# Output product of a fused kernel: eight of twelve token tiles as four pairs of a 2 by 2 block product with seven block products

## The diff under test

Tiles 0 to 3 are computed as before. Tiles 4 to 11 become four pairs. In a pair the left side is a 2 by 2 block matrix (2 tiles of 128 tokens by 2 halves of 512 features), and the right side WC is 2 by 2 as well (2 halves of 512 features by 2 halves of 256 columns). Instead of eight block products there are seven, by sums of blocks:

- the right side's four sums (W_T1 to W_T4, 512 x 256 each, as rounded part and rest) are made once by VectorE and ScalarE, around the last two sets and the first tiles: eight additions or subtractions, four roundings and four rests;
- for each pair, VectorE makes four sums of blocks of AB (SF), ScalarE rounds seven blocks into SIDE in four instructions, and VectorE makes their rests in four;
- each of the seven block products is 12 matmuls of 256 columns (4 feature blocks, three terms), 84 in a pair, where two tiles had 48 matmuls of 512 columns;
- the seven products accumulate in four half banks, some of which are copied between products (ScalarE, into MID), and VectorE, ScalarE and GpSimd add them into OS;
- the last tile is stored in two halves.

The rounded tiles of the first four tiles lie in other buffers than before (XT and TX). The diff, cut to its core:

```diff
-            ABS = [ph("ABS0", [P, 2, NF2, P], F32R)]
+            SIDE = [None, ph("SIDE1", [P, 2, 7, 4, P], F32R)]
             OS = ph("OS", [P, 2, DM], F32)
-            ph("GAP_SW", [P, 4, P], F32)
-            ABS.append(ph("ABS1", [P, 2, NF2, P], F32R))
+            ph("GAP_TX", [P, 8 * P], F32)
+            SIDE[0] = ph("SIDE0", [P, 2, 7, 4, P], F32R)
+            SF = ph("SF", [P, 4, 4, P], F32)
+        with ExitStack() as phase:
+            ph("GAP_TO_SW", [P, 232, P], F32)
+            WSUM = ph("WSUM", [P, 3, 4, 2 * P], F32)
...
+            for p in range(PLAIN, PAIRS):
+                for i in range(2):
+                    n = 2 * p + i
+                    if i == 0:
+                        sp.wait_ge(first_out, p - PLAIN + 1)
+                        sp.wait_ge(part_added, 3 * (p - PLAIN) + 2)
+                    else:
+                        sp.wait_ge(last_added, 2 * (p - PLAIN + 1))
+                        if p == PAIRS - 1:
+                            sp.dma_start(rows[n // NT, n % NT][:, DM // 2:], OS[:, 1, DM // 2:]).then_inc(st_out[1], 16)
+                        sp.wait_ge(part_added, 3 * (p - PLAIN + 1))
+                    if p == PAIRS - 1 and i == 1:
+                        sp.dma_start(rows[n // NT, n % NT][:, 0:DM // 2], OS[:, 1, 0:DM // 2]).then_inc(st_out[1], 16)
+                    else:
+                        sp.dma_start(rows[n // NT, n % NT], OS[:, i, :]).then_inc(st_out[i], 16)
+            sp.wait_ge(st_out[0], 16 * PAIRS)
+            sp.wait_ge(st_out[1], 16 * (PAIRS + 1))
...
+        def w_sum_place(i, e):
+            at = 2 * QT + MH if i == W_T3 else (0, 1, None, 2)[i] * MH
+            return XT[:, e].rearrange("p (k n) -> p k n", k=KT)[:, :, at:at + MH]
+        def w_block(e, row, col):
+            return WC[:, e, 4 * row:4 * row + 4, col * MH:(col + 1) * MH]
+        SPARE = RAWF[:, 0].rearrange("p (k x) n -> p k (x n)", x=2)
+        def w_whole(i):
+            return SPARE if i == W_T1 else WSUM[:, i - 1]
...
+        Y11, Y12, Z1, Z2, Z3, Z4, Y22 = range(7)
+        SIDE_GROUPS = (slice(Y11, Y12 + 1), slice(Z1, Z2 + 1), slice(Z3, Z4 + 1), slice(Y22, Y22 + 1))
...
+        def ab_part(p, x, half):
+            return AB[:, 4 * half:4 * half + 4, (2 * p + x) * P:(2 * p + x + 1) * P]
+        def side_source(p, g):
+            if g == 0:
+                return AB[:, :, 2 * p * P:(2 * p + 1) * P]
+            if g == 3:
+                return ab_part(p, 1, 1)
+            return SF[:, 2 * (g - 1):2 * g].rearrange("p x k n -> p (x k) n")
+        def side_place(p, g, e):
+            return SIDE[p % 2][:, e, SIDE_GROUPS[g]].rearrange("p x k n -> p (x k) n")
...
+            def part_product(p, which, moving, o, begin, end):
+                terms = [(ae, we, j) for ae, we in ((0, 0), (1, 0), (0, 1)) for j in range(4)]
+                for i, (ae, we, j) in enumerate(terms):
+                    last = mm(o, SIDE[p % 2][:, ae, which, j, :], moving(we)[:, j, :], begin and i == 0, end and i == len(terms) - 1)
+                last.then_inc(part, 1)
+            def result_pair(p):
+                b = pair_banks(p)
+                if p == PLAIN:
+                    pe.wait_ge(combined, OPS_SET * SETS)
+                    pe.wait_ge(mid_copied, 3 * SETS)
+                elif p == PLAIN + 1:
+                    pe.wait_ge(res_copied, 2 * PLAIN)
+                else:
+                    pe.wait_ge(part_added, 3 * (p - PLAIN - 1))
+                    pe.wait_ge(first_out, p - PLAIN - 1)
+                pe.wait_ge(side_lo, 4 * (p - PLAIN) + 1)
+                part_product(p, Y11, lambda e: w_block(e, 0, 0), b[:, 0], True, False)
+                pe.wait_ge(side_lo, 4 * (p - PLAIN) + 2)
+                if p == PLAIN:
+                    pe.wait_ge(w_sum_lo, 4)
+                part_product(p, Z2, lambda e: w_sum_place(W_T2, e), b[:, 1], True, True)
+                part_product(p, Z1, lambda e: w_sum_place(W_T1, e), b[:, 2], True, False)
+                pe.wait_ge(side_lo, 4 * (p - PLAIN) + 3)
+                part_product(p, Z3, lambda e: w_sum_place(W_T3, e), b[:, 3], True, False)
+                pe.wait_ge(part_copied, 3 * (p - PLAIN) + 1)
+                part_product(p, Y12, lambda e: w_block(e, 1, 0), b[:, 0], False, True)
+                pe.wait_ge(part_copied, 3 * (p - PLAIN) + 2)
+                part_product(p, Z4, lambda e: w_block(e, 1, 1), b[:, 2], False, True)
+                pe.wait_ge(side_lo, 4 * (p - PLAIN) + 4)
+                pe.wait_ge(part_copied, 3 * (p - PLAIN) + 3)
+                part_product(p, Y22, lambda e: w_sum_place(W_T4, e), b[:, 3], False, True)
...
             for f in range(NF2):
                 products(f, 0)
                 products(f, 1)
-            for t in range(TILES):
+            for t in range(2 * PLAIN):
                 result_tile(t)
+            for p in range(PLAIN, PAIRS):
+                result_pair(p)
...
+            def weight_sum_hi(i):
+                act.wait_ge(w_sum, W_READY[i])
+                act.wait_ge(seven, 7 * SETS if i == W_T3 else 7 * (SETS - 1))
+                nc.scalar.copy(w_sum_place(i, 0), w_whole(i)).then_inc(w_sum_hi, 1)
...
+            def side_part_hi(p, g):
+                if g == 0:
+                    act.wait_ge(combined, OPS_SET * (SETS - 1 if p < PAIRS // 2 else SETS))
+                    if p == PLAIN:
+                        act.wait_ge(seven, 7 * SETS)
+                        act.wait_ge(w_sum_lo, 4)
+                    elif p == PLAIN + 1:
+                        act.wait_ge(res_ready, 2 * PLAIN)
+                    else:
+                        act.wait_ge(part, 7 * (p - PLAIN - 1))
+                else:
+                    act.wait_ge(side_sum, 4 * (p - PLAIN) + SIDE_READY[g])
+                nc.scalar.copy(side_place(p, g, 0), side_source(p, g)).then_inc(side_hi, 1)
+            def part_copy(p, bank_, to, after):
+                act.wait_ge(part, 7 * (p - PLAIN) + after)
+                if p == PLAIN:
+                    act.wait_ge(mid_added, 2 * SETS)
+                    act.wait_ge(combined, OPS_SET * SETS)
+                else:
+                    if to == 0:
+                        act.wait_ge(part_added, 3 * (p - PLAIN))
+                    act.wait_ge(last_added, 2 * (p - PLAIN))
+                nc.scalar.copy(MID[:, to, 0:MH], pair_banks(p)[:, bank_]).then_inc(part_copied, 1)
+            def first_copy(p):
+                act.wait_ge(part, 7 * (p - PLAIN) + 5)
+                act.wait_ge(st_out[0], 16 * p)
+                nc.scalar.copy(OS[:, 0, 0:MH], pair_banks(p)[:, 0]).then_inc(first_out, 1)
...
+                    weight_sum_hi(W_T1)
                     middle(f, 1, 0, 0, 1, 3, 1)
+                    middle(f, 1, 2, 1, 3, 5, 0)
                     tile_hi(0)
-                    middle(f, 1, 2, 1, 3, 5, 0)
                     middle(f, 1, 3, 2, 4, 0, 2)
+                    weight_sum_hi(W_T2)
                 else:
                     middles(f, 1)
             tile_hi(1)
-            for t in range(TILES):
-                result(t)
-                if t + 2 < TILES:
-                    tile_hi(t + 2)
+            weight_sum_hi(W_T3)
+            weight_sum_hi(W_T4)
+            result(0)
+            tile_hi(2)
+            side_part_hi(PLAIN, 0)
+            result(1)
+            tile_hi(3)
+            side_part_hi(PLAIN, 1)
+            side_part_hi(PLAIN, 2)
+            result(2)
+            side_part_hi(PLAIN, 3)
+            result(3)
+            for p in range(PLAIN, PAIRS):
+                more = p + 1 < PAIRS
+                part_copy(p, 0, 0, 1)
+                if more:
+                    side_part_hi(p + 1, 0)
+                part_copy(p, 2, 1, 3)
+                if more:
+                    side_part_hi(p + 1, 1)
+                part_copy(p, 3, 2, 4)
+                if more:
+                    side_part_hi(p + 1, 2)
+                first_copy(p)
+                if more:
+                    side_part_hi(p + 1, 3)
...
+            def weight_whole(i, row, col, at):
+                dve.wait_ge(fc_free, NF2)
+                if i == W_T1:
+                    dve.wait_ge(w12_lo, 3 * (NF2 - 1))
+                else:
+                    dve.wait_ge(seven, 14 * (NF2 - 1))
+                if at > 0:
+                    dve.wait_ge(w_sum, at)
+                nc.vector.tensor_tensor(w_whole(i), w_block(0, row, col).bitcast(F32), w_block(1, row, col).bitcast(F32),
+                                        ALU.add).then_inc(w_sum, 1)
+            def weight_sum(to, x, y, op, at):
+                dve.wait_ge(w_sum, at)
+                nc.vector.tensor_tensor(w_whole(to), w_whole(x), w_whole(y), op).then_inc(w_sum, 1)
+            def weight_sum_lo(i, count):
+                dve.wait_ge(w_sum_hi, count)
+                nc.vector.tensor_tensor(w_sum_place(i, 1), w_whole(i), w_sum_place(i, 0).bitcast(F32), ALU.subtract).then_inc(w_sum_lo, 1)
+            def side_sums(p):
```

(135 more changed lines are left out.)

## What the kernel has to compute

```python
def _moe2_ref(x, w1, w2, w3, w_out):          # x is 1536 x 512
    a = x @ w1                                 # w1, w2: 512 x 1024
    b = x @ w2
    h = a * b @ w3                             # w3: 1024 x 1024
    return (h @ w_out).astype(np.float32)      # w_out: 1024 x 512
```

## Baseline

| what | before |
|---|---|
| device time, median of 3 runs | 743.94 us (743.61 to 744.69) |
| the profiled execution's own time | 744.19 us |
| span of the profile | 742.3 us |
| mean granted TensorE clock | 0.992 |
| busy TensorE / VectorE / ScalarE / GpSimd | 98% / 67% / 57% / 46% |
| chain of work that ended last | 93% TensorE, 3% VectorE, 1% ScalarE |
| output stage, the 288 matmuls with WC | 673.7 to 739.2 us of the span |
| VectorE busy in 676 to 710 us | 8.03 us of 34 |
| ScalarE busy in 676 to 710 us | 9.20 us of 34 |
| GpSimd busy in 676 to 710 us | 0.00 us of 34 |

### Its profile

The page is one execution under the profiler, slowest core; times in us unless marked ns, Lnnn a source line. Parts: engine busy times, 40 slices in busy tenths (PEclk is TensorE's granted clock), DMA queues, the critical chain, the costliest instruction groups (busy, mean ns, idle before and its releaser), DMA issues.

```text
span 742.3 us, 12862 instructions
## 1 busy us (share of the span) xinstructions
PE 728.7 (98%) x4913; PEld 599.8 (81%) x4913; DVE 498.7 (67%) x815; ACT 421.9 (57%) x750; POOL 343.3 (46%) x258
## 2 busy tenths in 40 slices
PE   7899999999999999999999999999999999999998
PEld 5567777777767788888888888878789999998886
DVE  6888888888855577677776777775876465543211
ACT  4366766667646888877767677764343322323221
POOL 5068787787875647642222224440204666451000
PEclk9799999999999999999999999999999999999999
DMA  8235546546321352000000033003110011000111
GB/s 166 64 91 137 139 120 152 147 112 163 94 54 39 116 158 71 1 0 1 1 2 0 1 113 110 5 28 89 55 30 28 30 30 54 4 1 21 51 43 57
DMA packets 66877, 47.77 MB, mean 64 GB/s; under 512 B 30528, under 2 KB 59136, under 8 KB 66816
## 3 DMA queue, kind: packets, MB, share of 16 engines
q1 hardware_dynamic: 66816, 46.95, 23.2%
HBM read 28.35 MB, written 3.15 MB: 42 GB/s over the span
## 4 chain that ended last, share of the span: by engine, by line
PE 93%; DVE 3%; ACT 1%; issue 1%; DMA 0%; POOL 0%; SPq 0%; DVEq 0%; ACTq 0%
PE psum L1158 91%; PE psum L1163 1%; DVE psum L1687 1%; PE psum L690 1%; DVE OPS L1622 1%; DMA RAWQK<-in_k 0%; DVE MROW L1687 0%; ACT P L1465 0%; DVE psum L1655 0%; PE psum L1236 0%; DVE YS L886 0%; DVE TX L897 0%; POOL G L558 0%; DVE psum L1662 0%; DVE psum L1668 0%
## 5 line engine op out<-in xcount | busy, mean ns | idle before, releaser
L558 POOL TENSOR_TENSOR G<-TT,G 128x512 fp32r<-128x512 f32 x47 | 61.0, 1299 | 150.1 <-ACT G L437 150.1
L1852 POOL TENSOR_TENSOR PSUMS<-PSUMS,P 128x768 f32<-128x768 f32 x64 | 108.1, 1690 | 17.0 <-ACT P L1465 9.1
L1465 ACT ACTIVATE P<-psum 128x768 f32<-128x768 f32 x96 | 76.3, 809 | 46.3 <-PE psum L1158 46.0
L1687 DVE TENSOR_REDUCE psum<-psum 128x1 f32<-128x768 f32 x90 | 86.3, 959 | 19.5 <-PE psum L1158 18.5
L1158 PE MATMUL psum<-G,WSPLIT 128*128 128x512 f32 x360 | 86.8, 390 | 0.2 <-POOL G L558 0.2
L1158 PE MATMUL psum<-XT,WSPLIT 128*128 128x512 f32 x360 | 86.5, 389 | 0.0
L485 DVE SCALAR_TENSOR_TENSOR HH<-UU,ABSB,psum 128x512 f32<-128x512 f32 x48 | 35.9, 748 | 69.1 <-ACT TT L415 69.0
L1158 PEld LDWEIGHTS psum<-G,WSPLIT 128*128 128x128 f32 x360 | 67.3, 188 | 15.1 <-POOL G L558 0.9
L1158 PEld LDWEIGHTS psum<-XT,WSPLIT 128*128 128x128 f32 x360 | 67.6, 188 | 14.0
L1158 PE MATMUL psum<-P,V 128*32 128x194 f32 x1536 | 76.0, 332 | 0.1
L1158 PE MATMUL psum<-XT,SW 128*128 128x384 f32 x384 | 71.7, 334 | 0.0
(11 more groups left out here) (137 smaller groups left out, 1422.6 us busy)
## 6 DMA issues: line engine op xcount, KB each, us to landing
W3R<-in_moe_w SPq DMA_DIRECT2D x8, 512.0 KB, 3.6
RAWF<-in_moe_w SPq DMA_DIRECT2D x16, 256.0 KB, 3.3
RAWQK<-in_q SPq DMA_DIRECT2D x16, 192.0 KB, 3.2
RAWQK<-in_k SPq DMA_DIRECT2D x16, 192.0 KB, 3.8
BQS<-OPS SPq DMA_DIRECT2D x16, 192.0 KB, 2.8
OPS<-OPS SPq DMA_DIRECT2D x16, 192.0 KB, 3.1
V<-in_v SPq DMA_DIRECT2D x16, 192.0 KB, 2.7
XT<-XH SPq DMA_DIRECT2D x64, 48.0 KB, 2.0
```

Source lines behind the costliest of these rows:

```text
L558: nc.gpsimd.tensor_tensor(G[:, n % 2, 1, :], TT[:, n % 4, :], G[:, n % 2, 0, :].bitcast(F32), ALU.subtract).then_inc(g_lo, 1)
L1465: nc.scalar.activation(P32[:, (2 * u + n) % 4, :, 0:QS].rearrange("p (x y) n -> p x y n", x=2), score_banks(u, n).rearrange("p x (y n) -> ...
L1687: nc.vector.tensor_reduce(rows[:, n:n + 1], maxima_banks(u, n), AX.XY, ALU.max).then_inc(sm_free, 1)
L1852: nc.gpsimd.tensor_tensor(total, P32[:, (2 * u) % 4, :, 0:QS] if n == 1 else total, P32[:, (2 * u + n) % 4, :, 0:QS], ALU.add).then_inc(p_ ...
```

## Expected

The prediction took TensorE, whose matmuls run without a gap, to bound the output stage. Its terms, -3.4 + 0.4 + 0.3 - 0.3 = -3.0 us, gave 740.9 us, range 739.8 to 743.8.

## On the chip

About level: a run takes 0.28% less time than it did.

The changed kernel takes 742.00 us (median of 8 runs, 741.43 to 743.05) where the kernel before takes 744.05 us beside it: a ratio of 0.9972 with a 95% interval of 0.9963 to 0.9982, so 2 us or 0.28% faster. The prediction was 740.9 us.

What follows compares the result with a forecast made beforehand.

Steps and rivals of the forecast that it cites:

- The price of a matmul of 256 columns: Output stage on TensorE: 336 matmuls at 0.120 us, 40.2 us, replace 192 of 512 columns, 43.6 us; 3.4 us gained.
- 0.4 us added because the weight load might not quite hide: Pairs on TensorE: a weight load before each matmul, about 0.115 us, must hide under 0.12 us; 0.4 us allowed.
- Slower, if the load sets the pace at 0.14 us: Strongest rival, pairs on TensorE: 336 matmuls take 47.0 us, kernel 747.4 us; break-even 0.130 us; slower overall 0.14.
- VectorE falling behind inside each pair: Weaker rival: VectorE, forecast at 8.3 of 10.1 us, falls behind, some 1 us a pair; slower overall 0.14.
- 0.3 us for the weight sums ahead of tile 3: Plain tiles: the weight sums make VectorE's list long before tile 3; 0.3 us allowed.
- 0.3 us less at the end: Tail: an addition of 256 columns, about 0.42 us, replaces the 0.58 us copy, with a smaller store; 0.3 us less.

## Review

### Why the prediction was right in its direction and short by a microsecond

The forecast was 3.0 us less (743.94 to 740.9 us); measured was 2.0 us less (744.05 to 742.00 us), faster and inside the range.

The main cause of the gain is that TensorE, which works without a gap and sets the end, has less to stream: eight tiles of 5.44 us became four pairs of 10.08 us, 3.2 us less. With two of the four pairs put back to plain tiles, the stretch from the first tile to the end grew by 1.57 us, 0.8 us a pair. The main cause of the microsecond that is missing is that TensorE waits 2.0 us in the four tiles that the change doesn't touch. With nothing but two neighbouring instructions swapped on ScalarE and two on VectorE, the waits went and the kernel took 739.53 us.

Point by point, as the prediction had it:

- *The price of a matmul of 256 columns, 0.120 us, from a line through 384 and 512 columns: 3.4 us gained.* The price was right, 0.1200 us. The gain was 3.2 us, since a plain tile is 24 x 0.2267 = 5.44 us and eight of them are 43.5 us (the forecast took 43.6, as its 0.227 held the end of the last matmul), while four pairs are 40.3 (forecast 40.2).
- *0.4 us added because the weight load might not quite hide.* It hides: nothing was lost. But the margin is thin. With the moving tiles cut to 192 and to 128 columns the spacing was 0.1117 us in both, which is the pace of the loads: 16 of them at the start of the kernel before follow each other at 0.111 us. By the Trainium skill, page "TensorE: Matmul & The Clock Gate", section "LDWEIGHTS (loading the stationary operand)", a load takes its columns divided by 1.2 in ns, 107 ns for 128. The spacing agrees with it within 5%. A single load is recorded longer, 188 ns with 128 columns and 110 ns with 32, but the 78 ns between them are 0.81 ns a column, nearly the rule's 0.83. The 0.4 us was not needed; it made up, by luck, for 0.4 of the 1.7 us that the forecast left out at the waits below.
- *Slower, if the load sets the pace at 0.14 us.* That did not happen. No row of the kernel before gives the 0.14 us; the floor measured 0.1117 us, a fifth lower. Had it been above 0.130 us, the matmuls would have lost time.
- *VectorE falling behind inside each pair.* It did not: the forecast was 8.3 us of work in 10.1 us, measured 8.19 us busy in 10.09, and the pairs follow each other at 10.08 to 10.09 us.
- *0.3 us for the weight sums ahead of tile 3.* This is the step that failed: it measured 2.0 us, at tiles 1, 2, 3 and the first pair (0.38, 0.81, 0.69 and 0.12 us). The mechanism was seen, VectorE's list growing long there, and its size was taken from the amount of work. The work fits: with both swaps, VectorE is busy for 20.06 of the 21.80 us of the four tiles and TensorE waits for nothing. What the amount did not show were two delays in the last set. The change moved one of ScalarE's copies ahead of the rounding of tile 0, so VectorE idles for 1.85 us; and two of VectorE's instructions there overlap GpSimd's additions and take 2.04 and 2.05 us instead of 1.22. With the swap on ScalarE alone the kernel took 739.79 us, with the one on VectorE alone 739.84 us, with GpSimd's additions of the last two sets cut to one column (their result left out) 739.92 us. Either swap is enough, and the cut leaves 0.2 us of wait, because the tiles had some slack and only the delays together used it up.
- *How it reached tiles 2 and 3.* ScalarE works in program order: it waited 4.53 us for the fourth weight sum before it copied tile 0's result and rounded tile 2, and 3.64 us for that sum's rest before it copied tile 1's result and rounded tile 3. With the last set as in the changed kernel and only this later order put right, on ScalarE and on VectorE, the waits at tiles 2 and 3 went, the one at tile 1 stayed, and the kernel took 740.69 us.
- *0.3 us less at the end.* It measured 0.4 us. With the last tile stored in one transfer again, the end grew by 0.29 us, so of the two causes that the forecast named, a shorter last addition and a smaller last store, the store is most of it.

The sum by what the traces show is -3.2 + 0 + 2.0 - 0.4 = -1.6 us from the first plain tile to the end. The medians say 2.05 us, with an interval of 1.3 to 2.8 us that holds both. Where the 0.4 us between them lies is not shown; ahead of the output stage TensorE does the same in both kernels, and when it gets there differs by more than that from one execution to the next.

### What to carry to other kernels

When a change trades matmuls for additions, price the matmuls by their columns, but read the lists of the helper engines in order: add up for each what stands between two deadlines, with the gaps, and not only the busy share of the stage. Work that is to be prepared "once, beside the rest" arrives where the engines change from one stage to the next, and there the order of two neighbouring instructions was worth 2 us, as much as the whole change brought. Before going to smaller tiles, look for the floor of the weight load: from 256 columns (0.120 us) to 128 (0.1117 us) half of the columns saves 7% of the time.

### What the runs showed of the hardware

- With 128x128 float32r weights loaded for every matmul, the spacing is 0.2267 us at 512 columns, 0.173 at 384, 0.120 at 256 and 0.1117 at both 192 and 128. From 256 upwards it is a line of 0.0533 us per 128 columns plus 0.0133 us; below some 236 columns, where that line meets 0.1117 us, the floor sets the pace (an estimate from these spacings). With weights of 32 columns the attention's matmuls of 194 columns go at 0.038 us, so the floor belongs to the wide weights.
- A VectorE addition of two SBUF operands, 128x1024 elements, takes 1.22 us alone and 1.92 to 2.05 us beside a GpSimd addition, which itself goes from 1.0 to between 1.6 and 1.9 us. With GpSimd's additions cut to one column all three long ones took 1.22 to 1.23 us. The VectorE sum that starts at 673.00 us ends 1.08 us after the GpSimd addition that it overlaps (673.96 us), nearly its whole 1.22 us, and the two other long ones end 1.09 us after theirs. The Trainium skill, page "SBUF — State Buffer", section "SBUF: two separate sides", says that of a VectorE instruction with two SBUF inputs and a GpSimd instruction that reads SBUF the one that starts first holds their shared port pair for the whole instruction. The three agree with that: each ends nearly one full addition after GpSimd's, as if it had only begun then.
- The stages ahead of tile 0 differ by up to 3 us between traces of the changed kernel and its variants, and it goes with the granted clock. Where that was 0.69 to 0.71 of full speed in 20 to 40 us of the span (the changed kernel, either swap alone, two pairs, 128 columns) tile 0 starts at 673.97 to 675.25 us; where it was 0.91, at 672.75 to 673.41 us; and at 672.14 us in the kernel with both swaps, where it was 0.97. For a stage at the end, the time from its own start to the end of the span is the steadier measure: with either swap alone and with both it is 64.91 to 64.97 us.
